# Second local scores in the first ones' bank, sums behind the last round, POOL scaling in thirds

## The edit

Beside the ffn (jobs behind the opening) SL 1 no longer takes a turn of its own: it goes to the bank of SL 0 of its unit, and all later jobs of the unit shift by one. So SL 1 waits for the subtraction of SL 0, where it waited for the exponentials of SC, and R 0 of the next unit waits for those of SC. The sum of the second group and the reciprocals of a unit (but for the last one) stood in DVE's order ahead of the work of the job five places behind SL 1, which is the first output; they now follow the work of the job four places behind it, which is the last round. POOL scales the weights of units 9 to 15 in nine operations, where it took three.

```diff
--- before.py
+++ after.py
@@ -119,9 +119,11 @@
              1, 7, 2, 3, 2, 3]
     assert len(BANKS) == OPENED
 
+    BESIDE_TURNS = [n - sum(job[0:2] == ("SL", 1) for job in beside[:n + 1]) for n in range(len(beside))]
+
     def bank_of(kind, i, u):
         n = number[kind, i, u]
-        return BANKS[n] if n < OPENED else 6 + (n - OPENED) % 2
+        return BANKS[n] if n < OPENED else 6 + BESIDE_TURNS[n - OPENED] % 2
 
     def last_on(bank, n):
 
@@ -780,12 +782,12 @@
                 if scored is not None and scored < BESIDE and scored != 1:
                     sum_both(dve, scored)
 
+
                 at_once = behind(("SL", 1), n - 1) == UNITS - 1
                 scored = behind(("SL", 1), n - (1 if at_once else 2))
                 if scored is not None and scored >= BESIDE and (at_once or scored < UNITS - 1):
                     sum_local(dve, scored, 0)
-                scored = behind(("SL", 1), n - (1 if at_once else 5))
-                if scored is not None and scored >= BESIDE and (at_once or scored < UNITS - 1):
+                if at_once:
                     sum_local(dve, scored, 1)
                     reciprocals(dve, scored)
                 if kind == "SC":
@@ -805,6 +807,10 @@
                 elif kind == "O" and i == 1:
                     copy_coarse(dve, u)
                     write_x_both(dve, u)
+                scored = behind(("SL", 1), n - 4)
+                if scored is not None and BESIDE <= scored < UNITS - 1:
+                    sum_local(dve, scored, 1)
+                    reciprocals(dve, scored)
                 scored = behind(("SC", 0), n - 3)
                 if scored is not None and scored < BESIDE and scored != 1:
                     reciprocals(dve, scored)
@@ -831,11 +837,21 @@
 
             def normalise(gp, u):
                 gp.wait_ge(recip_done, u + 1)
-                gp.tensor_tensor(p_c(u), p_c(u), across(recips(u, slice(0, CB)), CB, SD), ALU.mult)\
-                    .then_inc(normc_done, 1)
+
+                pieces = 3 if u > max(CHUNKS_AHEAD_OF) else 1
+                for part in range(pieces):
+                    n = CB // pieces
+                    blocks = slice(n * part, n * (part + 1))
+                    last = gp.tensor_tensor(p_c(u)[:, blocks, :], p_c(u)[:, blocks, :],
+                                            across(recips(u, blocks), n, SD), ALU.mult)
+                last.then_inc(normc_done, 1)
                 for g in range(2):
-                    gp.tensor_tensor(p_l(u)[:, slots(g), 0:KW], p_l(u)[:, slots(g), 0:KW],
-                                     across(recips(u, stat(g)), GW, KW), ALU.mult).then_inc(norml_done, 1)
+                    for part in range(pieces):
+                        n = GW // pieces
+                        at = slice(GW * g + n * part, GW * g + n * (part + 1))
+                        last = gp.tensor_tensor(p_l(u)[:, at, 0:KW], p_l(u)[:, at, 0:KW],
+                                                across(recips(u, slice(CB + at.start, CB + at.stop)), n, KW), ALU.mult)
+                    last.then_inc(norml_done, 1)
```

## The program it belongs to

```python
def _attn_ref(q, k, v):              # (4, 8, 576, 64)
    q_d, k_d, v_d = (mean over groups of 4 tokens)
    out_up = np.repeat(sm_attn(q_d, k_d, v_d), 4, axis=2)      # coarse, 144 keys
    mask = np.abs(pos[:, None] - pos[None, :]) < 4
    scores = np.where(mask, scale * q @ k.T, -1e9)
    attn = np.exp(scores - max)
    attn = attn / (np.sum(attn, axis=-1, keepdims=True) + 1e-9)
    return out_up + attn @ v

x = attention transposed to (2304, 512)
h = x @ w_in;   x = (np.maximum(h, 0) + alpha * np.minimum(h, 0)) @ w_out     # 512 -> 2048 -> 512
h = x @ w2_in;  out = np.where(h > 0, h, np.exp(np.minimum(h, 0)) - 1) @ w2_out
```

## The kernel as it stood

| | |
|---|---|
| time, median of 3 runs | 906.2 us (905.9 to 907.9) |
| the profiled execution | 905.44 us, its span 903.3 us |
| PE busy | 895.9 us (99%) |
| PE weight loads busy | 831.9 us (92%) |
| DVE busy | 536.3 us (59%) |
| ACT busy | 301.3 us (33%) |
| POOL busy | 281.4 us (31%) |
| share of the chain that ended last | PE 73%, DVE 1%, ACT 0% |

### Profiler output for the unedited kernel

The page is one execution under the profiler, slowest core; times in us unless marked ns, Lnnn a source line. Parts: engine busy times, 40 slices in busy tenths (PEclk is TensorE's granted clock), DMA queues, the critical chain, the costliest instruction groups (busy, mean ns, idle before and its releaser), DMA issues.

```text
span 903.3 us, 17048 instructions
## 1 busy us (share of the span) xinstructions
PE 895.9 (99%) x6555; PEld 831.9 (92%) x6555; DVE 536.3 (59%) x1033; ACT 301.3 (33%) x693; POOL 281.4 (31%) x402
## 2 busy tenths in 40 slices
PE   9999999999999999999999999999999999999998
PEld 7898989999999999999999998888898888889887
DVE  6776567555665354464465576566755657665563
ACT  5643334322422131231322233233432325332233
POOL 5999962222222054463575441100011100000000
PEclk9999999999999999999999999999999999999999
DMA  9985422122210035354272244444454443634411
GB/s 187 202 186 149 127 61 62 48 51 55 69 30 15 16 118 163 105 164 152 82 245 71 74 147 118 118 110 123 148 152 120 117 118 110 194 109 119 121 38 70
DMA packets 117807, 100.80 MB, mean 112 GB/s; under 512 B 63952, under 2 KB 80352, under 8 KB 117728
## 3 DMA queue, kind: packets, MB, share of 16 engines
q1 hardware_dynamic: 116512, 99.41, 39.8%
q10 hardware_dynamic: 1216, 0.30, 0.2%
HBM read 80.29 MB, written 19.40 MB: 110 GB/s over the span
## 4 chain that ended last, share of the span: by engine, by line
PE 73%; DVE 1%; ACT 0%; issue 0%; DVEq 0%
PE ps L269 24%; PE ps L271 24%; PE ps L270 24%; PE ps L581 0%; DVE common L328 0%; PE ps L569 0%; PE ps L557 0%; PE ps L541 0%; PE ps L528 0%; PE ps L549 0%; PE ps L517 0%; DVE xT L737 0%; PE ps L537 0%; ACT xT L1061 0%; DVE stats L719 0%; DVE stats L707 0%
## 5 line engine op out<-in xcount | busy, mean ns | idle before, releaser
L271 PE MATMUL ps<-common,w_hi 128*128 128x384 f32 x768 | 258.2, 336 | 0.0
L270 PE MATMUL ps<-common,w_hi 128*128 128x384 f32 x768 | 258.1, 336 | 0.0
L270 PEld LDWEIGHTS ps<-common,w_hi 128*128 128x128 f32 x768 | 144.6, 188 | 0.0
L271 PEld LDWEIGHTS ps<-common,w_hi 128*128 128x128 f32 x768 | 144.3, 188 | 0.0
L269 PE MATMUL ps<-common,w_out_lo 128*128 128x384 f32 x384 | 133.3, 347 | 0.4 <-DVE common L350 0.4
L269 PE MATMUL ps<-common,w_in_lo 128*128 128x384 f32 x384 | 132.8, 346 | 0.4 <-DVE common L328 0.2
L346 ACT ACTIVATE common<-act_g 128x384 fp32r<-128x384 f32 x96 | 50.5, 526 | 210.5 <-PE ps L271 127.3
L1028 ACT ACTIVATE act_g<-act_g 128x384 f32<-128x384 f32 x96 | 50.5, 526 | 195.1 <-DVE act_g L1024 195.1
L269 PE MATMUL ps<-w_hi,common 128*128 128x512 f32 x288 | 113.6, 394 | 0.0
L271 PE MATMUL ps<-w_hi,common 128*128 128x512 f32 x288 | 113.5, 394 | 0.0
L270 PE MATMUL ps<-w_out_lo,common 128*128 128x512 f32 x288 | 113.5, 394 | 0.0
(11 more groups left out here) (116 smaller groups left out, 1417.4 us busy)
## 6 DMA issues: line engine op xcount, KB each, us to landing
ring<-w_in_parts SPq DMA_DIRECT2D x168, 256.0 KB, 2.6
w_in_parts<-parts SPq DMA_DIRECT2D x8, 1280.0 KB, 5.7
out<-xT SPq DMA_DIRECT2D x18, 256.0 KB, 2.2
xT<-in_moe_w_in SPq DMA_DIRECT2D x16, 256.0 KB, 4.7
xT<-in_moe_w_out SPq DMA_DIRECT2D x16, 256.0 KB, 4.4
raw<-in_moe_w_in SPq DMA_DIRECT2D x16, 256.0 KB, 6.3
w_in_parts<-parts SPq DMA_DIRECT2D x8, 512.0 KB, 3.2
w_stage<-in_moe_w_out SPq DMA_DIRECT2D x16, 256.0 KB, 2.6
```

The lines of the kernel that those rows point to most:

```text
L270: pe.matmul(psum, l_hi, r_lo, start=False, stop=False)
L271: return pe.matmul(psum, l_hi, r_hi, start=False, stop=stop)
```

## On the chip

About level: a run takes 0.23% less time than it did.

The kernel after takes 903.22 us (median of 17 runs), the kernel before 905.65 us beside it; the ratio is 0.9977, 95% interval 0.9969 to 0.9984, so 2.1 us faster by the ratio. The forecast of 905.8 us, with 904.7 to 907.0 us as range and "within 0.2%" as the likeliest case, missed it.

The account below looks back on a forecast made before the run. TensorE was taken to bound the kernel where the change acts. About 0.3 us from the bank and 0.2 to 0.5 us from the tile boundary, against 0.1 to 0.2 us of new waits, net 0.4 us less: 905.8 us, range 904.7 to 907.0.

Parts of the forecast that it names:

- within 0.2%: Whole kernel: the case that its time changes by no more than 0.2% either way, chance 0.86.
- the matmuls' two gaps, 0.35 and 0.21 us: Visible TensorE gaps beside the first ffn, 142 to 160 us and 230 to 240 us, claimed to limit the gain.
- a few tenths behind late weights: Extra gain allowed beyond the two gaps: a few tenths hidden in matmuls whose weights came late.
- the banks give 0.3 us, at one wait for the exponentials: At a second local score's weight load: the bank change removes its wait for the coarse scores' exponentials, 0.3 us.
- The new wait, for the first scores' subtraction: After the bank change: should be over before it matters, as the first local scores stand one burst earlier.
- the sums act only at the tile boundary near 237 us: Where two ffn tiles meet: earlier sums and reciprocals let the splits of x end earlier, removing TensorE's wait.
- the estimate of 0.2 to 0.5 us: Gain expected at the tile boundary from earlier sums and shorter POOL operations together.
- POOL's shorter operations help at the boundary: At the tile boundary: POOL operations cut from 0.91 us to about a third help the splits end early enough.
- new waits cost 0.1 to 0.2 us: Where the sums now stand ahead of the last chunk's activation: perhaps 0.1 to 0.2 us lost.
- The strong way to the other side: Sums delay the second product's activation 1.31 us in about eleven units: 909.3 us; slower by over 0.2%, chance 0.06.
- The sum: Bank and tile-boundary gains less new waits: net 0.4 us less, giving 905.8 us.

## Looking back

### Why the prediction was wrong

The main cause of the gain is the order of VectorE's work at the output of a unit (two heads of the attention): the sum of the second group of local scores and the reciprocals (1.1 to 1.3 us) stood ahead of the write of x, and the write frees the PSUM bank for which TensorE's next coarse transpose waits. With the sums moved behind the last of the rounds that transpose q and k, and nothing else changed, the kernel took 903.91 us beside 905.42 us (ratio 0.9987, 0.9977 to 0.9996), and TensorE got ahead by 0.68 us at each of two transposes. With the sums moved behind the write instead, so later than they ever stood, the ratio was the same, 0.9986 (0.9976 to 0.9996). With one more sum ahead of the write the waits grew from 0.73 and 0.75 us to 0.96 and 0.97 us, and the ratio was 1.0027 (1.0014 to 1.0039). The second part is the banks: alone they gave 0.9989 (0.9977 to 1.0001). Both together gave 903.03 us, ratio 0.9976 (0.9966 to 0.9985), which is the whole change (903.22 us, 0.9977), and 0.9 us less than the sums alone.

- *That the matmuls' two gaps, 0.35 and 0.21 us, and a few tenths behind late weights bound what can come back.* This is the step that failed, in three ways. The waits were looked for from 120 us on, but the ffn's matmuls run from 35.5 us on, and jobs stand between them all along; TensorE got ahead by 1.9 us between 44 and 125 us. The gap was read in matmuls, whose drawn length covers the start of a wait: where the weight load came 0.73 us late, the matmul showed 0.41 us; at the six scores the loads showed 2.1 us, the matmuls 0.2 us. And of the view of waits from 120 to 320 us only the last of these lines was counted:

```profile
PEld ps L549 <- DVE xT L737: 0.8, 1, 0.8
PEld ps L269 <- DVE common L328: 0.7, 2, 0.5
PEld ps L269 <- DVE common L350: 0.7, 1, 0.7
...
PEld ps L537 <- ACT p_cs L625: 0.3, 1, 0.3
```

Of the others, the coarse transpose near 123 us gave back 0.60 us with the whole change, the low part of g (the activated first product, which VectorE splits for the second one) near 146 us 0.57 us, and the splits of the next tile's x near 237 us 0.61 us. The Trainium skill, "Perfetto Trace Analysis", section "Identifying the Most-Contended Engine", says that matmul busy time is no good measure of how near a kernel is to its roofline, because pipelined matmuls look smaller, and names the busy share of the weight loads, beside another figure, to use in its place. This trace agrees about the matmuls: they were busy for 99% of the span before and after, and TensorE's order got ahead by 2.84 us between 44 us and the end of the attention. The weight loads' share was 92% both times as well; what showed the gain were the waits ahead of single loads.
- *That the banks give 0.3 us, at one wait for the exponentials.* Right mechanism, wrong wait and wrong size. The wait that was counted, near 131 us, is the 0.25 us that a load behind a finished wait shows anyway, and it gave nothing back. Ahead of it three others of 0.54, 0.44 and 0.39 us gave back 0.6 us with the banks alone. The new wait, for the first scores' subtraction, was indeed over: one of 0.2 us is left.
- *That the sums act only at the tile boundary near 237 us.* Wrong. They gave 1.36 us (2 x 0.68) at transposes in the middle of the first tile that the forecast did not have. At the boundary 0.60 us came back, a little over the estimate of 0.2 to 0.5 us, but this is not shown to be the sums' doing: the thirds alone gave 0.56 us there with the sums in their old place, and the sums behind the write, still ahead of the splits, gave 0.55 us.
- *That POOL's shorter operations help at the boundary.* Not borne out. With POOL's scaling undivided the splits still took 2.65 us, but they began earlier, and TensorE got ahead by the same 0.60 us there. With the thirds alone the ratio was 0.9994 (0.9984 to 1.0004), and with the thirds left out of the change the time did not rise.
- *That new waits cost 0.1 to 0.2 us.* About right for the whole change: 0.23 us near 139 us, wherever the sums stand behind the last round. With the old banks the sums cost another 0.42 us near 63 us, where they held up the maximum of the coarse scores and so the exponentials for which a score waited; the new banks take this wait away.
- *The strong way to the other side*, 0.3 us lost in each of eleven units because the sums delay the activation, did not come. Near 84 us VectorE had been idle for 0.7 us behind the last round's pooling, and took most of the sums there. (Eleven times 0.3 us above the 906.2 us of the forecast is 909.5, not 909.3.)
- *The sum.* The forecast gave a gain of 0.4 us from 906.2 us, the median of three runs. The same kernel in 17 runs has 905.65 us, so some 0.55 us of the miss of 2.6 us is the starting value, and the rest the gain, 2.1 us by the ratio where 0.4 us was expected.

By the parts' ratios, banks 1.0 us and sums 1.2 us make 2.2 us, and the whole change has 2.1 us. In the traces, banks (1.18), sums (1.88) and thirds (0.85) add up to 3.9 us where the whole has 2.84: the waits near 146 and 237 us are counted up to three times, since each part alone already shifts VectorE enough against GpSimd or TensorE.

What stays open: why the profiled executions of all three kernels with the new banks lose 0.6 to 1.0 us ahead of 44 us, before the first job that these banks move. No run isolated it, so what the banks are worth is known to some tenths of a microsecond only.

### What to carry to other kernels

Look for the cost of a wait at the weight loads, over the whole stretch in which the code acts, and not at the gaps between matmuls at the end of it, and take off the 0.25 us that a load shows when its wait was long over. On a busy in-order engine, put first what frees a buffer that the bounding engine asks for next, and put statistics that have two units of slack behind it (here that was worth 0.68 us at each of two transposes). Two parts can also cover each other's cost: the sums' new place lengthened a wait that the new banks removed. When three small parts remove the same waits, test the change without each: one of them may add nothing.

### What the runs showed of the hardware

A VectorE operation beside GpSimd's took twice its time here (1.14 us, alone 0.56 us), and tenths of a microsecond of shift decided whether it did. Before, the low part of g near 146 us ran into GpSimd's scaling:

```profile
145.78 1.14 DVE L350 TENSOR_TENSOR common<-act_g,common 128x384 fp32r<-128x384 f32 x1 [0.59 <-ACT common L346]
```

```profile
145.09 1.42 POOL L837 TENSOR_TENSOR p_ls<-p_ls,stats 112x324 f32<-112x324 f32 x2
```

```profile
146.98 0.19 PEld L269 LDWEIGHTS ps<-common,w_out_lo 128*128 128x128 f32 x1 [0.67 <-DVE common L350]
```

With the banks alone changed the same operation began 0.45 us later and GpSimd's 0.29 us earlier; it took 0.56 us, and TensorE's wait of 0.67 us was gone:

```profile
146.23 0.56 DVE L352 TENSOR_TENSOR common<-act_g,common 128x384 fp32r<-128x384 f32 x1 [0.59 <-ACT common L348]
```

```profile
144.80 1.42 POOL L839 TENSOR_TENSOR p_ls<-p_ls,stats 112x324 f32<-112x324 f32 x2
```

With only GpSimd's scaling in thirds it took 0.79 us and TensorE waited 0.32 us. The Trainium skill, "SBUF — State Buffer", section "SBUF: two separate sides", says that a VectorE operation with two SBUF inputs and a GpSimd operation that reads SBUF share a port pair, which the one that starts first locks for its whole length, and that the other one blocks. The trace agrees roughly: the operation that took 1.14 us ended at 146.92 us, 0.41 us behind the end of GpSimd's last scaling (145.09 + 1.42 = 146.51 us). Had it stood still until then, its 0.56 us would have ended 0.15 us later; GpSimd's times are rough. That it was the lock was not tried in a run of its own.
